# Value product of key chunk 0 as three one-pass products of high and low halves

### What is the reference?

```python
scores = scale * np.matmul(q, k.transpose(0, 1, 3, 2))
mask = block_i >= block_j          # blocks of 64 positions
scores = np.where(mask, scores, -1000000000.0)
scores = scores - np.max(scores, axis=-1, keepdims=True)
attn = np.exp(scores)
attn = attn / (np.sum(attn, axis=-1, keepdims=True) + 1e-09)
return np.matmul(attn, v).astype(np.float32)
```

### What does the change do?

For heads 0 to 27 the value product of key chunk 0 with queries 256 to 575 is taken out of the fp32 passes. ScalarE copies that part of `pT` to fp32r (`p_hi`), and VectorE subtracts it to get the low half (`pT_lo`, in place). Once for every two heads VectorE makes the same two halves of the values of chunk 0. TensorE multiplies high by high, high by low and low by high, each in one pass, after all other pieces of the head; group 3 of `head_max` moves behind the fp32 pieces and ahead of these three. GpSimd sets the ones (and zeros) beside the halves of the values, and TensorE waits for them at the start. The rest of the diff adds the four semaphores.

```diff
@@ -125,7 +125,15 @@
         sums = place("work", "sums", [BLK, 2, S // BLK])
         inv = place("work", "inv", [P, S])
         pT = place("work", "pT", [P, 2, P_AT[CH]])
-        attention_end, top["work"] = top["work"], mark
+        NSPLIT = NHEAD - 4
+        LATE = S - 256
+        pT_lo = nc.alloc_sbuf_tensor_at("pT_lo", [P, 2, P_AT[CH]], R32, offset=top["work"] - 4 * 2 * P_AT[CH])
+        attention_end = top["work"]
+        p_hi = place("work", "p_hi", [P, LATE], R32)
+        v_hi = place("work", "v_hi", [P, 4 * DH], R32)
+        v_lo = place("work", "v_lo", [P, 4 * DH], R32)
+        split_end, top["work"] = top["work"], mark
+
 
         xm = [[None, None], [None, None]]
         xm[0][1] = place("work", "xm_k_lo", [P, DC, NT], R32)
@@ -145,6 +153,7 @@
         assert max(top["work"], attention_end) <= top["w_mlp"] - 4 * DC * NT
         top["work"] = top["w_mlp"] - 4 * DC * NT
         xm[0][0] = place("work", "xm_k_hi", [P, DC, NT], R32)
+        assert split_end <= top["work"]
         top["work"] = mark
 
         top["x"] = x_mark
@@ -505,6 +514,9 @@
             nc.gpsimd.affine_select(out=ident[:, :], in_=ident[:, :], pattern=[[-1, P]], compare_op=ALU.not_equal,
                                     fill=1.0, base=0, channel_multiplier=1).then_inc(const_done, 1)
             nc.gpsimd.memset(xT[:, :, 0:1], 0.0)
+            for half in (0, 3):
+                nc.gpsimd.memset(v_hi[:, half * DH:half * DH + DH].bitcast(F32), 1.0)
+                nc.gpsimd.memset(v_lo[:, half * DH:half * DH + DH].bitcast(F32), 0.0)
             nc.gpsimd.memset(v_sb[:, :, :, :].rearrange("p j c (a d) -> p (j c) a d", d=DH)[:, :, 0:4:3, :], 1.0).then_inc(pool_set, 1)
 
             def alone():
@@ -743,8 +755,42 @@
                     if k in (2, 6):
                         last.then_inc(pv_done, 1)
 
+            def head_pv_split(i, pieces):
+
+                j, cols = i // 2, slice((1 - i % 2) * P, (1 - i % 2) * P + P)
+                early, end = ps[:, OUTB, :], ps[:, OUTB + 1, 0:LATE]
+                for k in pieces:
+                    if k == 0:
+                        pe.wait_ge(v_loaded[j % 2], 16 * (j // 2) + 16)
+                        pe.wait_ge(row_copied, min(i + 2, NHEAD))
+                        wait(pe, o_copied, 2 * i - 1)
+                    if k == 2:
+                        wait(pe, o_copied, 2 * i)
+                    c = (0, 1, 1, 2, 3, 4)[k]
+                    at = P_AT[c] - c * P
+                    rows, q0 = min(P, S - c * P), max((k > 1) * 256, c * P)
+                    pe.wait_ge(exp_done, 5 * i + (1, 3, 3, 4, 5, 5)[k])
+                    if k < 2:
+                        last = mm(early[:, q0:256], v_sb[:, j % 2, c, cols], pT[:, i % 2, at + q0:at + 256],
+                                  start=(k == 0), stop=(k == 1))
+                        if k == 1:
+                            last.then_inc(pv_done, 1)
+                    else:
+                        mm(end[:, q0 - 256:], v_sb[0:rows, j % 2, c, cols], pT[0:rows, i % 2, at + q0:at + S],
+                           start=(k == 2), stop=False)
+
+            def head_pv_late(i):
+
+                cols, end = slice((1 - i % 2) * P, (1 - i % 2) * P + P), ps[:, OUTB + 1, 0:LATE]
+                pe.wait_ge(v_split, i // 2 + 1)
+                pe.wait_ge(p_split, i + 1)
+                mm(end, v_hi[:, cols], p_hi[:, :], start=False, stop=False)
+                mm(end, v_hi[:, cols], pT_lo[:, i % 2, 256:S], start=False, stop=False)
+                mm(end, v_lo[:, cols], p_hi[:, :], start=False, stop=True).then_inc(pv_done, 1)
+
             pe.wait_ge(const_done, 2)
             pe.wait_ge(aug_set, 1)
+            pe.wait_ge(pool_set, 2)
             head_max(0, (0, 1, 2, 3))
             head_row(0)
             pe.wait_ge(aug_copied, 16 * (NBUF - 1))
@@ -759,6 +805,13 @@
                 head_scores(i, (2, 3, 4))
                 if ahead:
                     head_max(i + 2, (1,))
+                if i < NSPLIT:
+                    head_pv_split(i, (0, 1))
+                    head_max(i + 2, (2,))
+                    head_pv_split(i, (2, 3, 4, 5))
+                    head_max(i + 2, (3,))
+                    head_pv_late(i)
+                    continue
                 head_pv(i, (0, 1))
                 if ahead:
                     head_max(i + 2, (2,))
@@ -1081,6 +1134,9 @@
                         rows, at = min(P, S - c * P), P_AT[c] - c * P
                         last = exp(pT[0:rows, i % 2, at + q0:at + q1], ps[0:rows, PBANK[j], col:col + q1 - q0], scale=SCALE)
                     last.then_inc(exp_done, 1)
+                    if i < NSPLIT and j == 2:
+                        act.wait_ge(exp_done, 5 * i + 2)
+                        nc.scalar.activation(p_hi[:, :], pT[:, i % 2, 256:S], ACT.Copy).then_inc(p_is_hi, 1)
 
             def copy_out(i, half):
 
@@ -1378,15 +1434,36 @@
                 vec.tensor_tensor(xm[w][1][:, :, :], xsum[w][:, :, :], xm[w][0][:, :, :].bitcast(F32),
                                   ALU.subtract).then_inc(xm_split, 1)
 
+            def split_v(j):
+
+                wait(dve, pv_done, 4 * j)
+                dve.wait_ge(v_loaded[j % 2], 16 * (j // 2) + 16)
+                mine = slice(DH, 3 * DH)
+                vec.tensor_copy(v_hi[:, mine], v_sb[:, j % 2, 0, mine]).then_inc(v_is_hi, 1)
+                dve.wait_ge(v_is_hi, j + 1)
+                vec.tensor_tensor(v_lo[:, mine], v_sb[:, j % 2, 0, mine], v_hi[:, mine].bitcast(F32),
+                                  ALU.subtract).then_inc(v_split, 1)
+
+            def split_p(i):
+
+                dve.wait_ge(p_is_hi, i + 1)
+                vec.tensor_tensor(pT_lo[:, i % 2, 256:S], pT[:, i % 2, 256:S], p_hi[:, :].bitcast(F32),
+                                  ALU.subtract).then_inc(p_split, 1)
+
             for i in range(NHEAD):
                 if i + 1 < NHEAD:
                     copy_row(i + 1)
                 if i + 2 < NHEAD:
                     head_reduce(i + 2, 0)
+                if i % 2 == 0 and i < NSPLIT:
+                    split_v(i // 2)
                 if WFIRST < i:
                     split_wm_lo(i - 1 - WFIRST)
                 if i + NBUF < NHEAD:
                     cast_hi(i + NBUF)
+                if i < NSPLIT:
+                    split_p(i)
+                if i + NBUF < NHEAD:
                     split_q_lo(i + NBUF)
                 if i + 2 < NHEAD:
                     head_reduce(i + 2, 1)
```

More of the change, by code:

```diff
@@ L282, in attention_moe_program @@
         names = ("pool_set const_done aug_made aug_copied aug_masked aug_set tops_cast hi_cast q_split k_split max_scores max_reduced max_row row_copied "
-                 "scores_t exp_done pv_done o_copied sums_chain norm_done wm_is_hi wm_split xm_tmp xm_summed xm_is_hi "
+                 "scores_t exp_done p_is_hi p_split v_split v_is_hi pv_done o_copied sums_chain norm_done wm_is_hi wm_split xm_tmp xm_summed xm_is_hi "
                  "xm_split k_done relu_done ksq_done ksq_is_hi ksq_split r_done rexp_done sig_done v_done y_done "
@@ L288, in attention_moe_program @@
         (pool_set, const_done, aug_made, aug_copied, aug_masked, aug_set, tops_cast, hi_cast, q_split, k_split, max_scores, max_reduced, max_row, row_copied,
-         scores_t, exp_done, pv_done, o_copied, sums_chain, norm_done, wm_is_hi, wm_split, xm_tmp, xm_summed,
+         scores_t, exp_done, p_is_hi, p_split, v_split, v_is_hi, pv_done, o_copied, sums_chain, norm_done, wm_is_hi, wm_split, xm_tmp, xm_summed,
          xm_is_hi, xm_split, k_done, relu_done, ksq_done, ksq_is_hi, ksq_split, r_done, rexp_done, sig_done, v_done, y_done,
```

### Where does the old version spend its time?

One profiled execution on the slowest core, in us unless ns is written; L12 is line 12 of the kernel. 1 busy time (PEld: TensorE's weight loads), 2 busy tenths in 40 slices (PEclk: granted clock), 3 DMA queues, 4 the chain that ended last, 5 costly groups with the idle time before them and its releaser, 6 DMA issues.

```text
span 781.1 us, 13310 instructions
## 1 busy us (share of the span) xinstructions
PE 753.4 (96%) x4026; PEld 657.2 (84%) x4027; DVE 476.5 (61%) x848; ACT 349.9 (45%) x673; POOL 182.7 (23%) x211
## 2 busy tenths in 40 slices
PE   5999999999999999999999999989999999999994
PEld 4778778777889999999999999778888788888883
DVE  7677777778487775948478697722212844454261
ACT  4667767766662624335162334122123734443250
POOL 3254454454200000000020000123232332324231
PEclk9999999999999999999999999999999999999998
DMA  5665666552000010010101061167110166341000
GB/s 162 185 200 184 215 200 189 162 162 85 23 9 1 1 41 1 1 40 1 41 1 41 1 236 68 38 239 274 36 45 28 40 235 251 115 168 35 18 27 9
DMA packets 43061, 74.39 MB, mean 95 GB/s; under 512 B 10061, under 2 KB 20470, under 8 KB 43012
## 3 DMA queue, kind: packets, MB, share of 16 engines
q1 hardware_dynamic: 38676, 64.30, 24.6%
q0 software_dynamic: 4336, 9.47, 3.6%
HBM read 65.31 MB, written 10.57 MB: 97 GB/s over the span
## 4 chain that ended last, share of the span: by engine, by line
PE 93%; DVE 3%; ACT 1%; issue 1%; ACTq 0%; POOL 0%; DVEq 0%; POOLq 0%
PE ps L788 21%; PE ps L790 21%; PE ps L789 21%; PE ps L741 12%; PE ps L719 4%; PE ps L720 3%; PE ps L694 3%; PE ps L934 2%; PE ps L778 2%; PE ps L697 2%; PE ps L855 1%; ACT we_hi L1212 1%; DVE ksq L1365 0%; PE ps L705 0%; DVE negm L1284 0%
## 5 line engine op out<-in xcount | busy, mean ns | idle before, releaser
L741 PE MATMUL ps<-pT,v_sb 128*128 128x320 f32 (+4 forms) x448 | 113.0, 376 | 0.0
L741 PEld LDWEIGHTS ps<-pT,v_sb 128*128 128x128 f32 (+1 forms) x448 | 77.0, 194 | 19.3 <-issue 8.6
L788 PE MATMUL ps<-we_hi,hT_hi 128*128 (+1 forms) x176 | 73.3, 417 | 2.0 <-DVE o_sb L1738 1.3
L788 PE MATMUL ps<-we_hi,xgT_hi 128*128 (+1 forms) x176 | 70.4, 400 | 1.5 <-issue 1.5
L789 PE MATMUL ps<-we_lo,xgT_hi 128*128 (+1 forms) x176 | 69.6, 396 | 0.0
L790 PE MATMUL ps<-we_hi,xgT_lo 128*128 (+1 forms) x176 | 69.6, 396 | 0.0
L789 PE MATMUL ps<-we_lo,hT_hi 128*128 (+1 forms) x176 | 69.4, 394 | 0.0
L790 PE MATMUL ps<-we_hi,hT_lo 128*128 (+1 forms) x176 | 69.3, 394 | 0.0
L1233 ACT ACTIVATE hT_hi<-ps 128x512 fp32r<-128x512 f32 x44 | 26.1, 597 | 94.4 <-PE ps L934 50.5
L518 POOL TENSOR_TENSOR hi<-qk_raw,hi 64x576 fp32r<-64x576 f32 x32 | 44.8, 1399 | 97.4 <-DVE aug L1311 97.2
L788 PE MATMUL ps<-xm_k_hi,wk_hi 128*128 128x384 f32 x192 | 65.1, 339 | 1.7 <-DVE ksq L1425 1.7
(11 more groups left out here) (256 smaller groups left out, 1676.6 us busy)
## 6 DMA issues: line engine op xcount, KB each, us to landing
we_raw<-w SPq DMA_DIRECT2D x12, 2048.0 KB, 12.2
qk_raw<-qkT SPq DMA_DIRECT2D x32, 576.0 KB, 3.9
v_sb<-v SPq DMA_DIRECT2D x16, 320.0 KB, 5.1
inv<-inv_scratch SPq DMA_DIRECT2D x32, 144.0 KB, 4.4
y_scratch<-ytok SPq DMA_DIRECT2D x6, 768.0 KB, 3.4
wk_raw<-w_k SPq DMA_DIRECT2D x8, 256.0 KB, 5.0
wv_raw<-w_v SPq DMA_DIRECT2D x8, 256.0 KB, 5.3
wr_raw<-w_r SPq DMA_DIRECT2D x4, 256.0 KB, 4.9
```

What stands on the lines that cost most here:

```text
L741: last = mm(ps[:, OUTB + half, q0 - 256 * half:q1 - 256 * half], v_sb[0:rows, j % 2, c, cols], pT[0:rows, i % 2, at + q0:at + q1], start=( ...
L788: mm(dst, a_hi, b_hi, start=(k == 0), stop=False)
```

### How fast was the old version?

| | before |
|---|---|
| time, median of 3 | 782.09 us (781.35 to 782.44) |
| time of the profiled execution | 782.88 us |
| its span | 781.1 us |
| TensorE busy | 753.4 us (96%) |
| VectorE busy | 476.5 us (61%) |
| ScalarE busy | 349.9 us (45%) |
| GpSimd busy | 182.7 us (23%) |
| share of the chain that ended last on TensorE | 93% |
| 100 to 140 us: TensorE, VectorE, ScalarE, GpSimd busy | 40.00, 32.05, 28.56, 18.41 us of 40 |
| granted clock of TensorE, 100 to 140 us | 1.00 |
| ScalarE waiting for TensorE at line 1091, 60 to 140 us | 18.3 us in 13 waits, longest 1.4 us |
| TensorE's first product | starts at 5.71 us |
| GpSimd's memset of `v_sb` | starts at 1.53 us, takes 1.16 us |

### What was expected?

The prediction took TensorE to bound the kernel throughout attention. It summed 782.1 us - 3.3 (TensorE's savings) + 2.5 (VectorE stalls) to about 781.3 us, range 778.9 to 784.4.

### Did it help?

New time over old: 0.9922, so faster.

The changed kernel takes 776.13 us (776.08 to 776.23, 4 runs) against 782.27 us (781.35 to 782.84, 4 runs): a ratio of 0.9922, 95% interval 0.991 to 0.9934. It is 6.1 us faster, outside the range of the prediction.

The account below looks back on a forecast made before the run.

Parts of the forecast that it names:

- a stall on VectorE worth 2.5 us: Group 3's load waiting for VectorE: even heads stall TensorE about 0.3 us, on 11 heads, 3.3 us full price, about 2.5 with slack.
- the heads gained 4.5 us and not 3.3: TensorE's path in attention: 0.10 to 0.14 us a head saved, 2.8 to 3.9 us over 28 heads, 3.3 in the sum.
- The chain of waits runs on TensorE alone: Attention stage: TensorE is busy throughout and the chain of waits runs on it alone, about 5.9 us a head.
- hardly any slack: Group 3 (line 697): its weight load starts when a VectorE reduction has ended, at 103.14, leaving hardly any slack.
- The exchange saves 0.09 us a head: Value product: two 320-column passes (0.54 us) leave, three one-pass products (0.45 us) come in, 0.09 us a head less.
- The closing gap: Next head's scores: 320-column products, not passes of 64, stand ahead, so a short gap may close; total gain 0.10 to 0.14 us a head.
- VectorE's added work: Ahead of group 3's reduction: a 320-column subtraction, about 0.40 us; on even heads a cast and subtraction too, 0.85 us in all.
- the 0.5 us that I gave it: Group 3 (line 697) moves behind all passes of chunks 1 to 4, about 0.5 us later, so odd heads break even.
- ScalarE and the memsets cost nothing: ScalarE's extra copy, about 0.45 us, fits its 1.4 us idle a head; four memsets end well before TensorE's first product.

### Why was the prediction wrong?

The main cause of the measured 6.1 us is the order of TensorE's work. With the changed order and the old fp32 passes the kernel took 778.48 us against 782.63, and 5.75 us a head instead of 5.90. With the one-pass products alone, in the old order, it took 782.74 us against 783.02, and 5.90 us a head. Both together give 5.73. The forecast of 781.3 us missed by about 5.2 us: a stall on VectorE worth 2.5 us did not come, the heads gained 4.5 us and not 3.3, and 1.7 us were a stretch at a lower clock that the changed kernel's profile did not have. These three come to 5.4 us, as near as single profiles allow.

What the chain of waits shows of one head, in us. "Order alone" is the changed order with the fp32 passes; "chunk 4 last" is the changed kernel with chunk 4's short passes, and group 3 just ahead of them, behind the three products; "exchange alone" is the old order with the three products.

| | before | changed | order alone | chunk 4 last | exchange alone |
|---|---|---|---|---|---|
| value product | 2.96 | 2.87 | 2.95 | 2.85 | 2.89 |
| group 3 of the maxima | 0.36 | 0.41 | 0.41 | 0.27 to 0.35 | 0.43 |
| next head's first score product | 0.32 | 0.12 | 0.12 | 0.32 | 0.32 |
| first products of the maxima | 0.28 | 0.34 | 0.29 | 0.28 | 0.28 |
| a head | 5.90 | 5.73 | 5.75 | 5.70 to 5.79 | 5.90 |

- **"The chain of waits runs on TensorE alone": wrong, and the root of the rest.** The prediction saw group 3's weight load start when a reduction had ended, and took it for hardly any slack; it was a wait. The two matmuls of group 3, 288 columns each, cost 0.36 us on the chain before, although 320 columns cost 0.15 each in the scores, and their weight load had stood idle 0.39 us until VectorE's reduction ended. With chunk 4 last the same two cost 0.27 us in most heads, and no wait of their load shows. So TensorE lost about 0.09 us there in every head, and VectorE's chain from the row product to group 3 set the pace. The matmul records hide it, because they overlap: TensorE shows 40.00 busy us of 40. With the exchange alone group 3 took 0.43 us and swallowed the 0.07 us that the products had saved. The Trainium skill says, under "Perfetto Trace Analysis", section "Tensor Engine Instruction (MATMUL, LD_WEIGHTS)", that a matmul's reported start is that of its prefetch and its end an estimate. This trace agrees as far as it shows: no idle time of the matmul stands beside the weight load's 0.39 us.
- **The exchange saves 0.09 us a head (0.54 out, 0.45 in): the size was nearly right, its worth was not.** The products measured 0.46 us. In the old order it was worth nothing; in the new order 5.75 - 5.73 = 0.02 us, since the first maxima products behind the row product rose from 0.29 to 0.34. The row product's weight load starts at 108.32, 0.06 us after VectorE's last reduction ended (107.51 + 0.75), and no longer ahead of its matmul, which also starts at 108.32. So VectorE probably holds TensorE there. With chunk 4 last, at the same work of all engines, the load starts 0.10 us ahead of its matmul (107.72 and 107.82) and the first maxima products cost 0.28; no run changed this wait by itself.
- **The closing gap, taken as 0.01 to 0.05 us a head: the mis-sized term; the order gave 0.15.** The next head's first score product fell from 0.32 to 0.12 us on the chain, 0.20 us, in the changed kernel and with the order alone. Chunk 4's short passes leave a gap behind them: before, it fell at the score product, and group 3 had a wait of its own; in the new order group 3 stands right behind chunk 4 and costs 0.41 us, 0.14 more than unhindered, so that one gap takes the place of both. With chunk 4 last, the 0.20 us returned and group 3 and the maxima products gave 0.06 to 0.14 and 0.06 us back; the three products were 0.02 us cheaper, and the time stayed at 775.92 us. So it is not the place of the short passes by itself that gains: the orders that gain have group 3 later than before in common. An order that moves group 3 alone wasn't run, and what the hardware does in the gap wasn't tested.
- **A stall of 0.3 us in 11 even heads, 2.5 us in the sum: it did not come.** VectorE's added work had been sized well (0.40 and 0.85 us; from the start of VectorE's copy of the row product to the start of the reductions that group 3 waits for, an odd head went from 102.55 - 99.80 = 2.75 to 106.00 - 102.86 = 3.14 us). But group 3 stands later than the 0.5 us that I gave it: from row product to group 3 the chain has 103.26 - 99.70 = 3.56 us before and 107.06 - 102.75 = 4.31 after, 0.75 us more. The sum over passes had left out the gap around chunk 4, which now lies ahead of group 3. That just covers the even heads: the load follows the reduction by 0.07 us, and odd and even heads alike take 5.73 us. With group 3 ahead of chunks 2 to 4 again, TensorE waits 0.93 us a head and the kernel takes 806.33 us; part of that is chunk 0's 0.54 us of passes, which no longer stand ahead of group 3.
- **ScalarE and the memsets cost nothing: right.** ScalarE still waits about 1 us a head for TensorE, and the first product starts at 5.67 us instead of 5.71.
- **The clock was left out of the sum.** In head 30, untouched by the change, 14 passes took 4.89 us before, with the granted clock at 0.78 and 0.88 in two stretches of 5 us, and 3.20 us after, at 1.00. The mean of a stretch mixes the full level, 2.4 GHz, with the lower one of 1.2 GHz. TensorE had stood idle just before in both cases, 1.82 and 1.87 us, so the change in that wait doesn't explain it. Nor does the old order bring it each time: with the exchange alone, in that order, the clock was at 1.00 from 190 to 200 us and at 0.88 from 490 to 500. A second profile of the changed kernel had its slow stretch at 480 us, and its ten times on that chip spread from 775.86 to 783.69 us; their median, 778.32, is 4.7 us below the kernel before, not 6.1. About 4.5 us of the 6.1 are thus the change's heads, and about 1.7 us is clock that, as far as these profiles show, was not the change's to give. The 0.43 us ahead of head 2 can't be counted for it either: with the same path in these heads, head 2's row product started at 22.03, 22.32 and 23.14 us in three profiles, against 22.75 before.

### What carries over to other kernels?

When an engine shows as busy throughout, look at its weight loads' idle time and at pieces that cost more on the chain than their columns: here a wait for another engine inside the loop ate all that was saved ahead of it. Move the piece that waits before making the pieces ahead of it cheaper, and price a change of order by itself, since here it was worth 0.15 of 0.17 us a head. Compare single profiles over the stretch that the change touches, and not over the whole span, where one stretch at the lower clock weighs as much as ten heads of gain.

### What did the hardware show that was not expected?

A pair of short passes (64 rows, 64 columns) costs 0.36 us on the chain, and its weight load stands idle for 0.22 or 0.23 us first, which nothing in the profile ends, in every order. The 256-column score product costs 0.32 us right behind such a pair and 0.12 behind passes of 320 columns. Two passes of 320 columns in fp32 take 0.54 us and three one-pass products 0.44 to 0.47, so the exchange gives 0.07 to 0.10 us where the passes are all that counts. The same kernel on the same chip ranged over 7.8 us (775.86 to 783.69), with mean granted clocks from 0.996 to 0.988.
